# First gate of a fused attention and two-layer kernel: a and b by seven products per pair of tiles

### What is the reference?

```python
# q, k, v: (4, 8, 576, 64), float32; chunks of 64 positions
scores = scale * q_c @ k_c.T ; attn = exp(scores - max) / (sum + 1e-9) ; out = attn @ v_c
x = out.transpose(0, 2, 1, 3).reshape(2304, 512)
# first layer: w_a, w_b (512, 1536), w_out (1536, 512)
x = ((x @ w_a) * (x @ w_b)) @ w_out
# second layer: w_in (512, 2048), w_out (2048, 512), a (4), b (2)
h = x @ w_in
P = a[0] + a[1]*h + a[2]*h**2 + a[3]*h**3 ; Q = 1 + |b[0]|*|h| + |b[1]|*h**2
out = (P / (Q + 1e-6)) @ w_out
```

### Which lines change?

For the ten chunks behind the first group, two tiles are worked at once. With the input d split in two halves, and a and b as the two columns of a 2 x 2 block product, the four blocks (a and b of two tiles) come from seven products of 2 x 3 matmuls (`seven`) instead of eight: a quad. The operands are sums of weight halves (S1 to S4, `sums`, POOL) and of x halves of the two tiles (T1 to T4, `make_t*`: POOL for the first pair of tiles, DVE for the others). The recombination uses PSUM accumulation: ACT copies P1 from bank A into bank B (`seed`), products are added onto it, ACT takes two intermediate values out (`copy_p7`, `copy_u2`), DVE adds them to banks (`corners`) and multiplies a with b. There are 30 quads in 15 blocks; in a block the second products of both tiles for the block before (`second_sum`, 24 matmuls each) stand between the two quads. Weights lie in four slots (`W_EVEN`, `W_ODD` for weights, `T_EVEN`, `T_ODD` for T); raw weights of even quads come into `stage`, those of odd quads into the slot's low half. `f_of(n)` is `G1 + n % 10`, `QPP` 10, `BPP` 5, `BLOCKS` 15, `QUADS` 30. Second-layer weights go into the same four slots by pairs of chunks (`round_w2`, `rest_w2`), and the last two x splits of that layer move from DVE to POOL. The diff, cut to what the texts speak of:

```diff
+    PAIRS = TILES // 2
+    BPP = GROUPS1 - 1
+    BLOCKS = PAIRS * BPP
+    QUADS = 2 * BLOCKS
+    QPP = 2 * BPP
+    HALF = 2 * P
+    A11, A12, S3, A22, S1, S2, S4, WO = (i * HALF for i in range(8))
+    SLOT = WO + D
+    W_EVEN, W_ODD, T_EVEN, T_ODD = range(4)
+    HI, LO = 0, 1
...
+        def first_w(half, start, n):
+            if start < SLOT:
+                assert start + n <= SLOT
+                return w[:, T_ODD, half, start:start + n]
+            return w[:, W_ODD, half, S4 + start - SLOT:S4 + start - SLOT + n]
...
+            for blk in range(BLOCKS):
+                if blk > 0:
+                    sp.wait_ge(p3_done, 2 * blk)
+                    load_ab(2 * blk + 1)
+                    sp.wait_ge(sum_done1, DC * 2 * blk)
+                else:
+                    sp.wait_ge(out_done, G1)
+                load_wo(2 * blk + 1)
+                if 2 * blk + 4 < QUADS:
+                    sp.wait_ge(ws_ready, 3 * (2 * blk + 3))
+                    load_ab(2 * blk + 4)
+                if 0 < blk < BLOCKS - 1:
...
+            def sums(n):
+
+                pool.wait_ge(ab_loaded[n % 2], 32 * (n // 2 + 1))
+                if n == 1:
+                    pool.wait_ge(out_done, G1)
+                half = lambda at: raw_w(n, at, at + HALF)
+                nc.gpsimd.tensor_tensor(half(S1), half(S3), half(A22), ALU.add).then_inc(s1_done, 1)
+                pool.wait_ge(s1_done, order_of_sums(n) + 1)
+                nc.gpsimd.tensor_tensor(half(S2), half(S1), half(A11), ALU.subtract).then_inc(s2_done, 1)
+                nc.gpsimd.tensor_tensor(half(S3), half(A11), half(S3), ALU.subtract).then_inc(sums_done, 1)
+                pool.wait_ge(s2_done, order_of_sums(n) + 1)
+                nc.gpsimd.tensor_tensor(half(S4), half(A12), half(S2), ALU.subtract).then_inc(sums_done, 1)
+
+            def rest_ws(n):
+                if not in_stage(n):
+                    pool.wait_ge(sums_done, 2 * order_of_sums(n) + 2)
+                for i, (at, to) in enumerate(W_CUTS):
+                    pool.wait_ge(ws_hi_done, 3 * n + i + 1)
+                    nc.gpsimd.tensor_tensor(w[:, w_slot(n), LO, at:to], raw_w(n, at, to), w[:, w_slot(n), HI, at:to],
+                                            ALU.subtract).then_inc(ws_ready, 1)
+
+            def rest_wo(n):
+                pool.wait_ge(wo_hi_done, n + 1)
+                nc.gpsimd.tensor_tensor(w[:, w_slot(n), LO, WO:SLOT], raw_w(n, WO, SLOT), w[:, w_slot(n), HI, WO:SLOT],
+                                        ALU.subtract).then_inc(wo_ready, 1)
...
+            for i in T_ORDER:
+                rest_t(0, i)
+            rest_ws(0)
+            rest_wo(0)
+            sums(2)
+            for blk in range(BLOCKS):
+                sums(2 * blk + 1)
+                rest_ws(2 * blk + 1)
+                if blk < BLOCKS - 1:
+                    rest_ws(2 * blk + 2)
+                if blk > 0:
+                    rest_wo(2 * blk)
+                rest_wo(2 * blk + 1)
+                if 2 * blk + 4 < QUADS:
+                    sums(2 * blk + 4)
+                if blk > 2 * BPP:
+                    rest_w2(0, blk - 2 * BPP - 1)
+            for i in range(PPF2):
...
+            def seven(n, bank, at, right, onto=False):
+
+                i = 0
+                for kb in range(2):
+                    (lh, ll), (rh, rl) = w_pair(w_slot(n), at + kb * P), right(kb)
+                    for left, moving in ((lh, rh), (lh, rl), (ll, rh)):
+                        last = nc.tensor.matmul(ps[:, bank, 0:TILE], left, moving, start=i == 0 and not onto, stop=i == 5,
+                                                skip_group_check=onto)
+                        i += 1
+                return last
...
+            def quad_head(n):
+                A, B, F = n % 2, 2, 3
+                pe.wait_ge(ws_ready, 3 * (n + 1))
+                if n % QPP == 0:
+                    pe.wait_ge(t_ready, T_OPS * (n // QPP + 1))
+                if n < 2:
+                    pe.wait_ge(product_done, PLAIN + 2)
+                else:
+                    pe.wait_ge(prod1_done, n - 1)
+                seven(n, A, A11, x_at(n, 0, 0)).then_inc(p1_done, 1)
+                if n == 0:
+                    pe.wait_ge(product_done, PLAIN + 3)
+                else:
+                    pe.wait_ge(c21_done, n)
+                seven(n, F, S3, x_at(n, 0, 1)).then_inc(p7_done, 1)
+                pe.wait_ge(seeded, n + 1)
+                seven(n, B, S2, t_at(n, T2), onto=True).then_inc(p6_done, 1)
+
+            def quad_tail(n):
+                A, B, F = n % 2, 2, 3
+                seven(n, A, A12, x_at(n, 1, 0), onto=True)
+                pe.wait_ge(u2_copied, n + 1)
+                seven(n, B, S1, t_at(n, T1), onto=True).then_inc(p5_done, 1)
+                pe.wait_ge(p7_copied, n + 1)
+                seven(n, F, A22, t_at(n, T4), onto=True).then_inc(p4_done, 1)
+                pe.wait_ge(c22_done, n + 1)
+                seven(n, B, S4, x_at(n, 1, 1), onto=True).then_inc(p3_done, 1)
+
+            def second_sum(blk, ti):
+
+                k = 2 * blk + ti
+                pe.wait_ge(wo_ready, 2 * blk + 2)
+                pe.wait_ge(g_ready, SPG1 + 4 * blk + G1 + ti + 1)
+                for c in range(DC):
+                    pe.wait_ge(y_added, DC * k + c + 1)
+                    product3(ps[:, 4 + c, 0:TILE],
+                             [(w_pair(w_slot(fi), WO + c * P), both(g_hi, g_lo, 2 * ti + fi))
+                              for fi in range(G1)]).then_inc(sum_done1, 1)
...
+                if m % SPG2 < SPT2:
+                    pe.wait_ge(w2_ready, PPF2 * fp + 2)
+                if m == 0:
+                    pe.wait_ge(prod1_done, QUADS)
+                elif m == 1:
...
+            for blk in range(BLOCKS):
+                quad_head(2 * blk)
+                quad_tail(2 * blk)
+                if blk == 0:
+                    second1(PLAIN + 1)
+                else:
+                    second_sum(blk - 1, 0)
+                    second_sum(blk - 1, 1)
+                quad_head(2 * blk + 1)
+                quad_tail(2 * blk + 1)
+            first2(0)
+            second_sum(BLOCKS - 1, 0)
+            first2(1)
+            second_sum(BLOCKS - 1, 1)
...
+            def round_w(n, i):
+
+                at, to = W_CUTS[i]
+                if i == 0:
+                    act.wait_ge(ab_loaded[n % 2], 32 * (n // 2 + 1))
+                    if n >= 2:
+                        act.wait_ge(p3_done, n - 1)
+                else:
+                    act.wait_ge(sums_done, 2 * order_of_sums(n) + 2)
+                nc.scalar.copy(w[:, w_slot(n), HI, at:to], raw_w(n, at, to)).then_inc(ws_hi_done, 1)
...
+            def seed(n):
+                act.wait_ge(p1_done, n + 1)
+                if n == 0:
+                    act.wait_ge(product_done, PLAIN + 3)
+                else:
+                    act.wait_ge(prod2_done, n)
+                nc.scalar.copy(ps[:, 2, 0:TILE], ps[:, n % 2, 0:TILE]).then_inc(seeded, 1)
+
+            def copy_p7(n):
+                act.wait_ge(p7_done, n + 1)
+                act.wait_ge(g_ready, SPG1 + max(0, 2 * n - 2))
+                nc.scalar.copy(corner[:, 2 * (n % 2), :], ps[:, 3, 0:TILE]).then_inc(p7_copied, 1)
+
+            def copy_u2(n):
+                act.wait_ge(p6_done, n + 1)
+                act.wait_ge(g_ready, SPG1 + max(0, 2 * n - 3))
+                nc.scalar.copy(corner[:, 2 * (n % 2) + 1, :], ps[:, 2, 0:TILE]).then_inc(u2_copied, 1)
+
+            def round_g(n, ti):
+
+                blk = n // 2
+                act.wait_ge((prod1_done, prod2_done)[ti], n + 1)
+                if blk == 0:
+                    act.wait_ge(out_done, G1)
+                else:
+                    act.wait_ge(sum_done1, DC * (2 * (blk - 1) + ti + 1))
+                nc.scalar.copy(g_hi[:, 2 * ti + n % 2, :], corner[:, 2 * (n % 2) + 1 - ti, :]).then_inc(g_hi_done, 1)
...
+            for blk in range(BLOCKS):
+                n = 2 * blk
+                if blk > 0:
+                    round_g(n - 1, 0)
+                seed(n)
+                if blk > 0:
+                    round_g(n - 1, 1)
+                copy_p7(n)
+                copy_u2(n)
+                round_w(n + 1, 0)
+                pair, part = blk // BPP + 1, blk % BPP
+                if pair < PAIRS and part == 3:
+                    round_t(pair, T1)
+                    round_t(pair, T2)
+                    round_t(pair, T3)
+                if pair < PAIRS and part == 4:
+                    round_t(pair, T4)
+                round_w(n + 1, 1)
+                round_w(n + 1, 2)
+                if blk in X2_AT:
+                    round_x2(X2_AT[blk])
+                if blk > 2 * BPP:
+                    round_w2(0, blk - 2 * BPP - 1)
+                round_g(n, 0)
+                if blk < BLOCKS - 1:
+                    for i in range(3):
+                        round_w(n + 2, i)
+                round_g(n, 1)
```

(144 more changed lines are left out.)

442 lines of the change are left out of this document (245 added, 197 removed).

### What does the profiler show before the change?

How to read it: one execution, slowest core, us unless ns; L and a number is a source line. 1 busy time by engine, 2 the same in 40 slices (tenths; PEclk the granted TensorE clock), 3 DMA queues, 4 the chain that set the end, 5 groups by cost and what they waited for, 6 DMA issues and landing times.

```text
span 936.0 us, 13617 instructions
## 1 busy us (share of the span) xinstructions
PE 928.3 (99%) x5776; PEld 880.4 (94%) x5776; DVE 577.2 (62%) x792; ACT 438.7 (47%) x654; POOL 93.6 (10%) x77
## 2 busy tenths in 40 slices
PE   8999999999999999999999999999999999999998
PEld 8899989999999999999999999999999999999996
DVE  3655552233333322333344499997999899999987
ACT  4655554121211221122123468786676666665663
POOL 2100003110111111011022001110111001100000
PEclk9999999999999999999999999999999999999999
DMA  9744312010000010001011000110010001000102
GB/s 215 159 101 102 80 46 69 23 34 12 23 23 23 12 34 24 12 24 35 1 46 34 12 1 23 35 34 1 23 34 23 12 12 35 23 1 12 57 35 101
DMA packets 72061, 37.58 MB, mean 40 GB/s; under 512 B 57920, under 2 KB 64064, under 8 KB 72000
## 3 DMA queue, kind: packets, MB, share of 16 engines
q1 hardware_dynamic: 72000, 36.71, 15.3%
HBM read 31.98 MB, written 4.72 MB: 39 GB/s over the span
## 4 chain that ended last, share of the span: by engine, by line
PE 98%; DVE 1%; ACT 0%; POOL 0%; issue 0%; DVEq 0%; POOLq 0%
PE ps L387 56%; PE ps L512 21%; PE ps L430 14%; PE ps L306 3%; PE ps L330 2%; PE ps L348 2%; PE ps L302 1%; DVE y L823 0%; ACT tmp L574 0%; DVE tmp L833 0%; DVE tmp L852 0%; DVE tmp L846 0%; POOL tmp L274 0%; DVE tmp L839 0%; DVE tmp L843 0%
## 5 line engine op out<-in xcount | busy, mean ns | idle before, releaser
L387 PE MATMUL ps<-x_hi,w_hi 128*128 128x384 f32 x960 | 322.4, 336 | 0.1
L387 PE MATMUL ps<-x_hi,w_lo 128*128 128x384 f32 x960 | 321.4, 335 | 0.0
L387 PE MATMUL ps<-x_lo,w_hi 128*128 128x384 f32 x960 | 321.1, 334 | 0.0
L387 PEld LDWEIGHTS ps<-x_hi,w_hi 128*128 128x128 f32 x960 | 180.2, 188 | 2.9 <-DVE tmp L852 0.4
L387 PEld LDWEIGHTS ps<-x_lo,w_hi 128*128 128x128 f32 x960 | 180.2, 188 | 1.7
L387 PEld LDWEIGHTS ps<-x_hi,w_lo 128*128 128x128 f32 x960 | 180.2, 188 | 0.0
L758 DVE TENSOR_TENSOR tmp<-ps,tmp 128x384 f32<-128x384 f32 x72 | 40.2, 558 | 219.6 <-ACT tmp L635 210.5
L284 POOL TENSOR_TENSOR w_lo<-w_raw,w_hi 128x512 fp32r<-128x512 f32 x62 | 84.4, 1362 | 709.1 <-ACT w_hi L599 709.1
L635 ACT COPY tmp<-ps 128x384 f32<-128x384 f32 x62 | 29.9, 482 | 257.0 <-PE ps L387 257.0
L512 PE MATMUL ps<-w_lo,g_hi 128*128 128x512 f32 x288 | 112.9, 392 | 0.0
L512 PE MATMUL ps<-w_hi,g_lo 128*128 128x512 f32 x288 | 112.1, 392 | 0.0
(11 more groups left out here) (67 smaller groups left out, 1199.1 us busy)
## 6 DMA issues: line engine op xcount, KB each, us to landing
w_raw<-in_moe_w_out SPq DMA_DIRECT2D x26, 256.0 KB, 2.7
out<-y SPq DMA_DIRECT2D x18, 256.0 KB, 2.0
y<-in_q SPq DMA_DIRECT2D x16, 256.0 KB, 4.3
y<-in_k SPq DMA_DIRECT2D x16, 256.0 KB, 4.4
y<-in_v SPq DMA_DIRECT2D x16, 256.0 KB, 3.2
w_raw<-in_moe_w_in SPq DMA_DIRECT2D x16, 256.0 KB, 3.0
w_raw<-in_moe_w_a SPq DMA_DIRECT2D x10, 256.0 KB, 2.7
w_raw<-in_moe_w_b SPq DMA_DIRECT2D x10, 256.0 KB, 2.7
```

Source lines behind the costliest of these rows:

```text
L387: last = nc.tensor.matmul(dst, left, right, start=n == 0, stop=n == 3 * len(pairs) - 1)
```

### What were the times without the change?

| | |
|---|---|
| median of three runs | 938.41 us (937.95 to 938.48) |
| profiled execution | 937.76 us, span of its instructions 936.0 us |
| busy in that span | PE 99%, DVE 62%, ACT 47%, POOL 10% |
| attention with the merged first group | 0 to about 146 us |
| rest of the first layer, seam | to about 546 us |
| second layer | to 936 us |

### What was predicted before the run?

PE was taken to bound the kernel, by number of matmuls and waiting. -31.2 + 1.0 + 8.1 + 1.8 + 11 + 1.2 + 0.1 + 2.7 = -5.3 us gave 932.5, forecast 933 us by the median; own range 927 to 938.

### Faster or slower?

The edit saved 0.56% of the run time.

The changed kernel takes 931.98 us (median of seven runs, 930.95 to 935.19) against 938.41 before: ratio of the means 0.9944 (95% interval 0.9928 to 0.9960), so 0.56% faster; the medians differ by 0.69%, because three of the seven runs are 3 us longer than the rest. 933 was forecast. The profiled execution took 931.98 with a span of 930.2 us.

The account below looks back on a forecast made before the run.

Parts of the forecast that it names:

- 180 matmuls fewer: First layer behind the first group: 1260 matmuls replace 1440 for a and b, at 0.1733 us each: -31.2 us.
- hand-overs in a quad: PE waiting for ACT or DVE between a quad's products: nominally nothing late, three near ties in each quad, +1.0 us.
- stop at quad 1: First block: POOL's sums wait for the first group's last output products, so PE waits uncovered for weights: +8.1 us.
- its clock: Behind PE's long wait at quad 1: slower matmuls until the clock returns, sized from the kernel's start, +1.8 us.
- T operations: Odd quads, parts 1 to 3, pairs 0 and 1: DVE loses turns to POOL, c22 late and PE held, +11 us.
- attention: Attention units: POOL's make operations cost DVE turns at two-SBUF-input operations such as L744, delaying PE: +1.2 us (0 to 6).
- start of the seam: Passage into the second layer: first2(0) now waits for prod1 of the last quad, +0.1 us.
- second2(1): Second layer: its weight piece is rounded behind ACT's step m = 3, so PE waits: +2.7 us (0 to 4).
- The slower rival: PE at P6, P5 and P3 of each quad: hand-overs don't fit; 0.15 us lost on each gives 945; chance 0.17.
- The rival by which DVE isn't held: POOL's operations fall into gaps, so T costs 0 to 3 us: 923.6 us against the median; chance 0.25.
- Clock in short stops: Clock also falls in PE's 3.3 us waits for T: two more returns of 1.8 us, 937 us; chance 0.05.
- POOL as the bound: POOL's weight work comes after its turn each block, 1 us x 15, removed matmuls become waiting: 947 us; chance 0.08.

Follow-up runs that it names:

- the kernels without the lock: Two variants of the changed kernel: DVE's T operations of pairs 1 and 2 as memsets, 921.94 us; POOL's 28 later w_out1 rests as memsets, 922.45 us.
- all three edits: Changed kernel with the last second product inside quad 0, T operations spread over four blocks, and second-layer piece rounding two steps earlier: 909.42 us.
- the filled first stop: Changed kernel with 70 useless transposes in PE's wait at quad 1 and 25 before second2(1), all waits unchanged: 929.60 us.

### Why was the prediction right?

Point by point, against the spans (936.0 and 930.2):

| step | predicted | measured |
|---|---|---|
| 180 matmuls fewer | -31.2 | -31.2 (block 22.88, 5596 matmuls) |
| hand-overs in a quad | +1.0 | 0 (14.56 for two quads) |
| stop at quad 1 | +8.1 | +7.7 |
| its clock | +1.8 | +2.9 (0.3 of it not the clock) |
| T operations | +11 | +9.4 |
| attention | +1.2 | +0.95 (scatter of 1.5) |
| start of the seam | +0.1 | 0 |
| second2(1) | +2.7 | +2.8 |
| clock behind it | none | +1.7 |
| sum | -5.3 | -5.8 (spans: -5.8) |

Every step that was named is in the trace at its place, and undoing the large ones one by one gave back 8.2, 9.3 and 4.0 us. That the sum comes so close is partly luck: errors of both signs, 3 us down (T, hand-overs, first stop) and 3 up (the clock, twice), cancelled.

- *Hand-overs*: the addition gave zero and I put 1.0 on it. Zero was right. The cover is 0.14, which the addition had at 0.09, by a PE start of 0.19 that is 0.15 here (where PE really waits, as for c22 at 207.53, the matmuls stand as if the first had begun 0.17 behind it). The seed into PSUM took 0.46, less than the 0.48 taken from the copy to SBUF. The slower rival needed 0.08 late on each of 90; even 0.16 more on c22 cost only 0.02 to 0.04 a quad.
- *First stop*: POOL's third rest began as counted; the two rest_g fell beside it. Its clock was sized by the start of the kernel, 22 x 0.08, and came out 1.1 higher (1.6 to 3.1 in the profiles of the kernels that keep the stop unfilled).
- *T operations*: the order, DVE's next operation behind POOL's, was as the earlier trace rows had it. Each loses 0.97 (1.93 for 0.96), but rest_g and with it the first T operation came earlier than worked out, so 1.2 and 2.6 us were left of the 1.8 and 3.3. The rival by which DVE isn't held (923.6) is nearly what the kernels without the lock do, 921.9 and 922.5: the price was right, its condition false.
- *Clock in short stops*: I gave this 0.05 and one form (T stops of 3.3 us). It is the one step that was put at nothing and wasn't: 1.7 us of it stand behind the seam's 2.8 us stop, where nothing was predicted, and it comes and goes behind the 2.6 us ones.
- *POOL as the bound* never happened, nor in the kernel with all three edits.

### What carries over to other kernels?

When a kernel is bound by one engine, count what a change takes from it, then add up the waits that it makes, one by one and with a clock price for each; here 25 of 31 us went back, nearly all in three places, none of which is a hand-over inside a quad. Two-input DVE operations beside a busy POOL should be spread over the gaps (here no more than two in one place), each with a lost turn of about one POOL operation in reserve. Look at who stands in front of the first instruction of a new stage: the longest single stop came from the join with the stage before and shrank from 7.7 to 1.4 us by moving 12 matmuls.

### What was not expected of the hardware?

- Stops of 2.6 to 2.8 us cost nothing or nearly nothing in some profiled executions and 1.4 to 1.7 us of clock in others (the third part 8.59 in after and 10.16 with the filled first stop, the seam 6.00 in after and 4.38 with T of the first pair as memsets); behind stops of 1.2 no profile shows the clock fall (8.59 to 8.64 for 48 matmuls). It can fall after matmuls have resumed: some 1.5 us after at the seam, since 2 us at a mean of 0.61 are 0.4 at full and 1.6 at half clock.
- Transposes of 128 columns, in a stop, keep the clock: 14.83 instead of 17.44 for the same 84 matmuls, at a granted clock of 1.00 instead of 0.50.
- A copy by ACT from PSUM to PSUM (384 columns) takes 0.46 us, from PSUM to SBUF 0.48.
- POOL's split of 1536 columns, which the change moved to it, takes 4.21 us behind the seam (550.79), and a DVE operation that was ready then took 3.69 for about 1.0. It cost nothing that the chain shows.
